# Earlier additions, statistics and centring of normalised blocks, and their low parts made one slot later on VectorE

**Profiler page.** How to read it: one execution, slowest core, us unless ns; L and a number is a source line. 1 busy time by engine, 2 the same in 40 slices (tenths; PEclk the granted TensorE clock), 3 DMA queues, 4 the chain that set the end, 5 groups by cost and what they waited for, 6 DMA issues and landing times.

```text
span 1228.4 us, 23065 instructions
## 1 busy us (share of the span) xinstructions
PE 1185.3 (96%) x7930; PEld 1158.5 (94%) x7930; DVE 829.6 (68%) x2194; ACT 658.2 (54%) x1735; POOL 581.4 (47%) x793
## 2 busy tenths in 40 slices
PE   6899999999999999999999999999999999998988
PEld 5799999999999999999999999999999999988888
DVE  5565565777676688745567888655567888766664
ACT  5355555444577655445545665543445665555553
POOL 0133342343466577423334687712134688755652
PEclk9899999999999999999999999999999999999999
DMA  8757432333446544234333444322233444433321
GB/s 292 257 178 203 155 124 72 104 115 118 156 144 209 168 131 106 85 102 128 120 108 110 119 125 116 95 75 85 72 101 93 114 129 119 115 111 97 107 73 50
DMA packets 141052, 152.91 MB, mean 124 GB/s; under 512 B 66360, under 2 KB 108963, under 8 KB 140892
## 3 DMA queue, kind: packets, MB, share of 16 engines
q1 hardware_dynamic: 133320, 132.44, 36.3%
q0 software_dynamic: 7616, 18.99, 4.9%
HBM read 81.37 MB, written 59.03 MB: 114 GB/s over the span
## 4 chain that ended last, share of the span: by engine, by line
PE 83%; DVE 8%; ACT 3%; POOL 2%; issue 2%; DMA 2%; SPq 1%; ACTq 0%; POOLq 0%
PE bank L841 19%; PE bank L842 8%; PE bank L818 7%; PE bank L829 7%; PE bank L830 7%; PE bank L824 6%; PE bank L819 6%; PE bank L901 4%; PE bank L937 3%; PE bank L845 3%; PE bank L875 2%; PE bank L921 2%; PE bank L960 2%; PE bank L844 1%; DVE uts L1266 1%
## 5 line engine op out<-in xcount | busy, mean ns | idle before, releaser
L1032 ACT ACTIVATE ht<-bank 128x384 fp32r<-128x384 f32 x528 | 259.3, 491 | 498.2 <-PE bank L830 498.0
L1240 DVE SCALAR_TENSOR_TENSOR ht<-bank,ht 128x384 fp32r<-128x384 f32 x528 | 293.3, 556 | 310.0 <-ACT ht L1032 307.1
L841 PE MATMUL bank<-w,ht 128*128 128x384 f32 x1320 | 417.1, 365 | 13.2 <-DVE ub L1250 11.1
L842 PE MATMUL bank<-w,ht 128*128 128x192 f32 x1320 | 330.7, 251 | 0.0
L1503 POOL TENSOR_TENSOR ub<-ub,tmp 128x576 f32<-128x576 f32 x87 | 124.4, 1430 | 343.5 <-DVE ub L1248 272.8
L841 PEld LDWEIGHTS bank<-w,ht 128*128 128x128 f32 x1320 | 248.3, 188 | 20.5 <-issue 19.0
L842 PEld LDWEIGHTS bank<-w,ht 128*128 128x128 f32 x1320 | 251.6, 191 | 0.0
L818 PE MATMUL bank<-uth,w1h 128*128 128x384 f32 x528 | 188.9, 358 | 0.0
L829 PE MATMUL bank<-uts,w1s 128*128 128x384 f32 x528 | 180.0, 341 | 5.9 <-DVE uts L1268 5.9
L824 PE MATMUL bank<-utl,w1h 128*128 128x384 f32 x528 | 178.7, 338 | 0.0
L819 PE MATMUL bank<-uth,w1l 128*128 128x384 f32 x528 | 178.6, 338 | 0.0
(11 more groups left out here) (131 smaller groups left out, 2174.2 us busy)
## 6 DMA issues: line engine op xcount, KB each, us to landing
ub<-x_two SPq DMA_DIRECT2D x44, 288.0 KB, 3.2
mix<-mixed SPq DMA_DIRECT2D x44, 288.0 KB, 3.5
out<-ub SPq DMA_DIRECT2D x43, 288.0 KB, 2.1
xin<-in_x SPq DMA_DIRECT2D x12, 864.0 KB, 6.5
x_conv<-xin SPq DMA_DIRECT2D x12, 756.0 KB
f1t<-f_copy SPq DMA_DIRECT2D x44, 198.0 KB, 2.6
vch<-v_split SPq DMA_DIRECT2D x42, 192.0 KB, 2.8
mixed<-rowk SPq DMA_DIRECT2D x88, 74.2 KB
```

The source lines that it names most:

```text
L841: e.matmul(dn[t][:, 0:2 * D], hh, w2[ph][:, m, :], start=(m == 0), stop=False)
L842: mm = e.matmul(dn[t][:, 0:D], hl, w2[ph][:, m, 0:D], start=False, stop=False)
L1032: e.activation(hth[q % 4], up[q % 3][:, 0:TOK], ACT.Relu).then_inc(act_h, 1)
L1240: e.scalar_tensor_tensor(htl[q % 4], up[q % 3][:, 0:TOK], 0.0, hth[q % 4].bitcast(F32), ALU.max, ALU.subtract).then_inc(dve_l, 1)
```

**Starting point.**

| what | value |
|---|---|
| median of 3 runs | 1231.48 us (1228.89 to 1233.27) |
| the profiled execution | 1230.17 us, span 1228.4 us |
| TensorE busy | 1185.3 us, 96% |
| VectorE, ScalarE, GpSimd busy | 829.6, 658.2, 581.4 us (68%, 54%, 47%) |
| granted clock of TensorE, mean | 0.996 |
| chain that ended last | PE 83%, DVE 8%, ACT 3%, the rest 2% or less each |
| high part of a hidden tile (L1032, ScalarE) | 491 ns mean, 528 times |
| low part of a hidden tile (L1240, VectorE) | 556 ns mean, 528 times |
| block at 1126 us: `utl` L1265; `uts` L1266; L1268 | 0.55; 1.54; 0.29 us |
| block at 1130 us: aggregate L1320, negated mean L1325 | 0.30 us for three, 0.17 us |
| block at 1131 us: root L1076, `centre` L1087 | 0.30 us, 0.97 us for three |
| block at 1134 us: `centre_rest` L1092 | 0.83 us for three |

**Task.**

```python
# 1: causal 7-tap convolution over the sequence, softmax weights per head
x = einsum('hk,bskhg->bshg', softmax(weight), windows(x))
# 2: low rank mixing over the sequence, then a channel MLP 192 -> 768 -> 192
u = x + (x.transpose(0, 2, 1) @ U @ V).transpose(0, 2, 1)
x = u + maximum(u @ w_ch1, 0.0) @ w_ch2
# 3: real part of a 2D FFT, normalisation, a second channel MLP
u = x + real(fft(fft(x, axis=1), axis=2))
mu, var = mean(u, -1), mean((u - mu) ** 2, -1)
un = (u - mu) / sqrt(var + 1e-6)
out = u + maximum(un @ w2_ch1, 0.0) @ w2_ch2
```

**Change tried.** For 38 of the 42 blocks (`in_row`: the block before is transposed by DMA too) the loads are issued one slot earlier (slot 3 of block n-4 instead of slot 4), GpSimd's `add_mixed` runs in slot 0 instead of slot 2, the statistics in slot 1 instead of 3, aggregate and negated mean in slot 3 instead of 4, root and `centre` in slot 4 instead of 5, and `centre_rest` in slot 5 instead of slot 0 of the next block. For all 42, `whole_low` of the next block runs in slot 3 instead of slot 2; it stands behind `lows`, the groups, and aggregate and negated mean of that slot. Nothing that is computed changes.

```diff
--- before.py
+++ after.py
@@ -340,6 +340,10 @@
 
             return phase(n) == 1 and blocks[n] not in ((1, 0, 0), (1, B - 1, 0))
 
+        def in_row(n):
+
+            return by_dma(n) and by_dma(n - 1)
+
         def dma_count(n):
 
             return sum(by_dma(v) for v in range(n))
@@ -502,8 +506,8 @@
 
         def load_slot(n):
 
-            if by_dma(n) and by_dma(n - 1):
-                return n - 4, 4
+            if in_row(n):
+                return n - 4, 3
             return n - 3, 0 if by_dma(n) else 5
 
         mixed_at = {load_slot(n): n for n in range(LAST + 1) if phase(n) == 1}
@@ -1214,16 +1218,18 @@
                         spectrum_high(dft_at[(n, m)])
                     if (n, m) in t_last:
                         t_high(t_last[(n, m)])
-                    if m == 0 and ahead(n, 2) is not None and by_dma(n + 2):
+                    if m == 0 and ahead(n, 2) is not None and by_dma(n + 2) and not in_row(n + 2):
                         centre_rest(n + 2)
                     if m == 3 and ahead(n, 2) is not None and not by_dma(n + 2):
                         deviation(n + 2)
                         centre(n + 2)
                     if m == 4 and ahead(n, 2) is not None and not by_dma(n + 2):
                         centre_rest(n + 2)
-                    if m == 5 and ahead(n, 3) is not None and by_dma(n + 3):
+                    if ahead(n, 3) is not None and by_dma(n + 3) and m == (4 if in_row(n + 3) else 5):
                         deviation(n + 3)
                         centre(n + 3)
+                    if m == 5 and ahead(n, 3) is not None and in_row(n + 3):
+                        centre_rest(n + 3)
                     if n in (4, 5, 6) and m == 3:
                         weights_high(1, n - 4)
                     if m == 4 and n in (1, 2):
@@ -1470,15 +1476,15 @@
                     if m == 2 and ahead(n, 2) is not None and not by_dma(n + 2):
                         aggregate(n + 2)
                         less_mean(n + 2)
-                    if m == 3 and ahead(n, 3) is not None and by_dma(n + 3):
+                    if ahead(n, 3) is not None and by_dma(n + 3) and m == (1 if in_row(n + 3) else 3):
                         statistics(n + 3)
-                    if m == 4 and ahead(n, 3) is not None and by_dma(n + 3):
+                    if ahead(n, 3) is not None and by_dma(n + 3) and m == (3 if in_row(n + 3) else 4):
                         aggregate(n + 3)
                         less_mean(n + 3)
-                    if m == 2 and nx is not None and by_dma(nx):
+                    if m == 2 and nx is not None and not by_dma(nx):
+                        turned_low(nx)
+                    if m == 3 and nx is not None and by_dma(nx):
                         whole_low(nx)
-                    elif m == 2 and nx is not None:
-                        turned_low(nx)
                     if (n, m) in t_part:
                         sum_t(*t_part[(n, m)])
                     if (n, m) in dft_at:
@@ -1598,6 +1604,8 @@
             for n in range(LAST + 1):
                 nx, pv = following(n), previous(n)
                 for m in range(M6):
+                    if m == 0 and ahead(n, 3) is not None and in_row(n + 3):
+                        add_mixed(n + 3)
                     if m == 0 and pv is not None:
                         add_partial(pv)
                         if backward(pv) or mixed_order(pv):
@@ -1608,7 +1616,7 @@
                         refine(nx)
                     if m == 1 and n + 2 <= LAST and by_dma(n + 2):
                         apart(n + 2)
-                    if m == 2 and ahead(n, 3) is not None and by_dma(n + 3):
+                    if m == 2 and ahead(n, 3) is not None and by_dma(n + 3) and not in_row(n + 3):
                         add_mixed(n + 3)
                     if m == 5 and n + 2 <= LAST and by_dma(n + 2):
                         together(n + 2)
```

**Effect.** The kernel now needs 5.6% more time.

| | median us | runs | ratio to before (95%) |
|---|---|---|---|
| before | 1231.40 | 1228.89 to 1233.27 | |
| after | 1300.17 | 1298.23 to 1301.85 | 1.0562 (1.0546 to 1.0579) |

The change makes the kernel 5.6% slower, by 68.8 us; the spans of the profiled executions differ by 70.8 us (1299.2 against 1228.4). The mean granted clock of TensorE fell from 0.996 to 0.983.

The account below looks back on a forecast made before the run. TensorE, 96% busy, was taken as the bound. Low-part waits of 34 + 18 + 9 us, less 4 for centring and 3 for existing `uts` waits, gave +54 us; less a little for overlap, 1282 us, range 1256 to 1302.

Parts of the forecast that it names:

- Slower, by about 50 us: Whole kernel: TensorE waits for late low parts in 42 blocks; +54 us, less a little for overlap; slower 0.92.
- Blocks of the last stretch: Ten blocks where layer 3 runs alone: low parts late, less `uts` waits already there; 10 x (1.3 - 0.4) = 9 us.
- Blocks without rows outside the last stretch: 14 blocks with no group of rows in the fourth slot: low parts late by 1.3 us each, 18 us.
- Blocks with rows: 18 blocks with a group of rows in the fourth slot ahead of the low parts: 1.9 us each, 34 us.
- The earlier centring: ScalarE, ahead of the evacuation into `tmp`: 0.3 us gained per block of the last eleven, some 4 us in all.
- The additions are off the path: GpSimd's additions, moved earlier: claimed to be off the path, with no term in the sum.
- The way to the other side: TensorE's queue hides low parts that no longer meet GpSimd's addition; both waits nearly vanish: 1220 us; faster 0.05.

**Why the prediction was right, and the step that failed.**

The main cause of the 68.8 us: VectorE makes the low parts of the next block's rows too late. They now stand behind the low part of the sixth hidden tile, the groups of rows, and aggregate and mean in VectorE's in-order program, and TensorE, the bound of this kernel, waits 54.2 us for them instead of 5.9. With the low parts alone put back into the third slot, the rest of the change kept, the kernel took 1230.00 us (ratio 0.9991, 0.9980 to 1.0002): the loss lies in that one step. Some 17 us of it come by way of TensorE's clock, and 5.1 us lie in one block, in which the low parts also stand behind statistics that wait for GpSimd.

- **Slower, by about 50 us (right in direction; the range of 1256 to 1302 us held 1300, near its end).** The estimate was a deadline for each block: TensorE wants `utl` 1.05 us after its product for the sixth hidden tile, and VectorE can't have it before 1.5 us, with 0.45 us more for aggregate and mean. Measured in the last stretch: TensorE gets `utl` 2.06 us after that product and `uts` 2.81 us, with 0.86 and 0.31 us of idle time. With the low parts moved to the front of the slot the kernel took 1258.92 us, with aggregate and mean alone moved behind them 1272.01, so each thing ahead counts.
- **Blocks of the last stretch: 9 us forecast, less 3 of the centring's 4; 6.6 us measured. The sum is right because its terms are too small on both sides.** The delay for the low parts was put at 1.4 us and entered as 1.3 (its own terms give 2.27 - 1.22 + 0.45 = 1.5). Measured against the kernel with the low parts back in the third slot it is 12.75 - 11.04 = 1.71 us. The waits of the kernel before that fall away were undersized too: 0.4 for `uts` and 0.3 for the residual sum, together 0.7, where they measure 12.20 - 11.04 = 1.16 us. The forecast difference is 0.6 us per block, the measured one 0.55.
- **Why a delay is more than the idle time.** 1.71 us of delay show as 1.17 us of idle time. Matmuls on 384 columns follow each other every 0.18 us or so at full clock, though each is shown 0.34 us long, and idle time is counted from the end shown: so 0.16 us of each wait stay uncounted, and the first matmul behind it is 0.10 us longer. Two waits make 2 x 0.26 = 0.52 us, which is nearly the whole gap of 0.54. It is the same with the mean behind the low parts (12.33 - 11.04 = 1.29 us for 0.74 idle) and with the low parts in the fourth slot and nothing else changed (13.60 - 11.04 = 2.56, of which 0.49 idle on the residual sum and 1.53 on the low parts).
- **Blocks without rows outside the last stretch: 18 us forecast, 18.0 measured, by luck.** The forecast was 14 times 1.3 us. Two of the 14 blocks waited for nothing, and one, with low parts behind statistics that waited 2.12 us for GpSimd's addition, took 5.1 us more by itself.
- **Blocks with rows: 34 us forecast, 45.9 measured. This is the step that failed.** The term for what stands ahead was about right: `utl` is waited for 1.22 us there against 0.86 without rows, 0.36 more where 0.4 was forecast, and at full clock a block with these waits took 15.02 us against 13.14 before, 1.9 us more as forecast. What was missing is TensorE's clock, which the prediction put at nothing. In ten of the 18 such blocks the granted clock dropped to 0.50 (1.2 GHz) behind the waits, and the block took 16.3 to 17.1 us instead of about 15.1; these ten lost 16.6 us to it. By the mean clock the kernel lost 22.1 us to it, against 4.9 before; these 17 us are nearly all of the distance from the forecast 1282 to 1300. It is the waits that bring it: with aggregate and mean behind the low parts a block with rows waits 0.43 us less, no block behind the first 54 us loses clock in the profiled execution (mean 0.996), and the kernel is 28 us faster for 13.6 us less waiting. With the low parts in the fourth slot and nothing else changed, 15 of the 18 blocks with rows wait some 1.57 and 0.31 us, 13 of these drop to half clock and take 16.8 to 17.2 us, and 42.8 us in all are lost to the clock. The Trainium skill, "TensorE: Matmul & The Clock Gate", Part 1, says that the array's clock has just two levels and that the activity of TensorE chooses between them; the windows here agree on the levels: 1.00 in the stretch with a block's waits, 0.50 in the one behind them.
- **The earlier centring gains 4 us (right in kind, too small).** The wait on the residual sum fell from 0.90 to 0.42 us per block of the last stretch, where 0.3 was forecast, and from 11.1 to 5.1 us in all.
- **The additions are off the path (nearly right with the whole change, not with the low parts back).** With the whole change the statistics waited for them 2.6 us, nearly all of it in the one block that took 5.1 us more. With the low parts back in the third slot it was 26.6 us, up to 4.42 at once, and one block with a wait of 3.14 us for its low parts gave back 5.7 of the 6.7 us which the ten blocks of the last stretch had gained. So with the low parts in the third slot the early half of the change is worth nothing measurable; with them in the fourth it is worth 40.6 us (1340.81 without it, 1300.17 with it).
- **The way to the other side: both waits vanish once GpSimd's addition is out of the way.** Half of it happened: the first `uts` operation took up to 1.54 us beside GpSimd's addition before (mean 719 ns of 42) and takes 420 ns in all 42 after. The Trainium skill, "SBUF — State Buffer", section "SBUF: two separate sides", says that VectorE and GpSimd share one pair of ports, and that an instruction of VectorE with two inputs in SBUF and one of GpSimd that reads SBUF hold it in turn, each to its end while the other blocks. The trace before agrees, with `uts` ending at 1128.73 beside an addition that ends at 1128.45:

```profile
1127.19 1.54 DVE L1266 TENSOR_TENSOR uts<-whole,uts 64x256 fp32r<-64x256 f32 x1
1126.67 1.78 POOL L1508 TENSOR_TENSOR ub<-ub,mix 128x576 f32<-128x576 f32 x1
```

But the order in VectorE's program cost more than that gave.

Open: why ten of the blocks with rows lost the clock in the changed kernel and others did not. Three of the eight others waited less (0.78 to 1.23 us in all), but five waited the same 1.54 us. Nor is it the length of the wait alone: with the low parts in the fourth slot and nothing else changed, eight blocks of the last stretch waited 1.5 us each, at full clock. A kernel with the same waits and a clock held at its level wasn't tried, so the 17 us are worked out from the granted clock and not from a run by themselves. It is open too why GpSimd and the DMA fall behind when everything but the low parts is early.

**What to carry to other kernels.**

Before work is moved later on an engine that is not the bottleneck, write down the deadline: when does the bottleneck engine read the result, and what stands ahead of it in that engine's program, from the event that releases it. An engine that is 62% busy can still be late by 1.7 us, block after block. When the bottleneck is TensorE, take a delay from the starts of its matmuls and not from the idle time shown, which was 0.5 us short for two waits here, and look at the granted clock behind the waits. And where a sum comes out right, check its terms block by block: two of the three sums here were right with wrong terms in them.

**What the runs showed of the hardware.**

- A wait of TensorE costs more than its idle time: two waits of 0.43 and 0.31 us lengthened a block by 1.29 us, two of 0.86 and 0.31 by 1.71 us, at full clock in both. The first matmul behind a wait is shown with 0.44 us instead of 0.34, and the 0.16 us by which neighbouring matmuls overlap (0.34 us long, 0.18 us apart) are not in the idle time.
- The loss to the clock is no multiple of the waiting: 5.1 us lost at 40.6 us of waits on the low parts, 22.1 at 54.2, 42.8 at 70.3. It comes block by block, mostly 1.6 to 1.7 us at a time: in none of the later blocks, in eleven, and in 21.
- One program blocked at its head delays others far off: statistics that stand ahead of the low parts in VectorE's program waited 4.42 us for GpSimd's addition, and TensorE then waited 3.14 us for low parts that depended on neither the statistics nor the addition.
